# First convolution sums on GpSimd, an earlier gate matrix, and list copies on ScalarE in a fused convolution and two-layer expert kernel

### What does this kernel compute?

```python
# 2 x 3584 tokens, 192 wide. Softmax over 7 taps of each of 8 heads, then a causal convolution:
w = softmax(weight_gen, axis=-1)                     # [B, S, 8, 7]
x = einsum('bshk,bskhg->bshg', w, windows_of(x, 7))  # [7168, 192] after reshaping
# Layer 1: 8 experts, the best two of noisy logits for each token
noisy = x @ w_gate + log1p(exp(x @ w_noise)) * noise
for e in range(8):
    for k in range(2):
        out[mask] += top2_w[mask, k, None] * (relu(x[mask] @ w1[e]) @ w2[e])
# Layer 2: 8 experts, the best one, scaled by its softmax share
idx = argmax(out @ w_gate2); out2[mask] = gate_w[mask, None] * (relu(xe @ w1_2[e]) @ w2_2[e])
```

### Which lines change?

In the second chunk's convolution steps of pass 0 the first of the pairwise sums is made by GpSimd instead of VectorE. In every pass ScalarE copies the row lists, and the per-row scales of the second layer, between its two copies of the turned rows; GpSimd waits for them. ScalarE's expert loop has one body instead of two, choosing the weight buffer by a register. The first gate matrix is multiplied in the middle of the first convolution block; the last staged matrix is fetched ahead of the next expert's weights, and turned ahead of the counts. Side work of steps at or beyond the least number of tiles is done inside the tile when the tile exists. The first rows are turned after the wait for the routing table, and the wait for the end of the stores moves from GpSimd to SyncE.

```diff
@@ -538,18 +533,20 @@
             for e in range(4, 7):
                 stage_w2(e)
             store_block(0, NB - 1)
+            sp.wait_ge(w2_turned_ps, GATES_EARLY + 1)
+            stage_w2(E - 1)
             sp.wait_ge(w_lo_ready, 3)
             load_w1a(0, slice(1, 2))
             load_w1b(0, slice(1, 2))
             load_w2(0, slice(1, 2))
-            sp.wait_ge(w2_turned_ps, 4)
-            stage_w2(7)
             sp.wait_ge(w2_turned_ps, E - 1)
             load_chunk(1)
             load_noise(1)
             for p in range(PASSES):
                 sp.wait_ge(routed, p + 1)
                 experts(p)
+            sp.wait_ge(y_scattered, (first_tile(sp, PASSES - 1) + tile_bounds(sp, PASSES - 1, E - 1)[1] + 1) * SUBS16)
+            sp.sem_inc(results_seen, 1)
 
         @block.gpsimd
         def _(pool):
...
@@ -590,15 +587,6 @@
                         out=row[:, u, 0:XW if p < C else SCALED_W], out_offset=None, in_=x_rows[p],
                         in_offset=bass.IndirectOffsetOnAxis(ap=rows_of[:, u:u + 1], axis=0)).then_inc(rows_loaded, 16)
 
-            def copy_scales(g):
-
-                pool.wait_ge(rows_loaded, (g + 1) * SUBS16)
-                pool.sem_inc(rows_seen, 1)
-                i = nc.s_assert_within(g - g2, 0, 2 * MAXT - 1, skip_runtime_bounds_check_because="the tile is one of the last two passes")
-                nc.gpsimd.tensor_copy(scales[:, bass.ds(i * SUB, SUB)], row[:, :, XW]).then_inc(scales_copied, 1)
-                pool.wait_ge(scales_copied, g + 1)
-                pool.sem_inc(scales_seen, 1)
-
             def lists_ready(p):
 
                 pool.wait_ge(reads_listed, p + 1)
...
@@ -626,30 +614,35 @@
 
                 lists_ready(p + 1)
                 row_free(g0, k)
+                if p == 1:
+                    with pool.If(k + 1 >= n):
+                        pool.wait_ge(scales_copied, g0 + n + 1)
+                        pool.sem_inc(scales_seen, 1)
+                if p == 2:
+                    pool.wait_ge(scales_copied, g0 + k + 2)
+                    pool.sem_inc(scales_seen, 1)
                 read_rows(p + 1, nc.s_assert_within(k + 2 - n, 0, 1, skip_runtime_bounds_check_because="k is one of the last two"),
                           g0 + k + 2)
 
+            def convolve_first_sums(j):
+
+                pool.wait_ge(columns_made, j * 5 + 2)
+                pool.sem_inc(products_seen, 1)
+                nc.gpsimd.tensor_tensor(step_products[:, :, 0:3 * D], step_products[:, :, 0:3 * D], step_products[:, :, 3 * D:6 * D],
+                                        ALU.add).then_inc(columns_made, 1)
+
             def tile(p, g0, n, k):
 
-                if p < C:
-                    pool.sem_inc(scales_copied, 1)
-                if p == 1:
-                    with pool.If(k + 1 >= n):
-                        copy_scales(g0 + n)
-                if p == 2:
-                    copy_scales(g0 + k + 1)
+                if p == 0:
+                    with pool.If(k <= LAST[p]):
+                        convolve_first_sums(k)
                 with pool.If(k + 2 < n):
-                    if p == 3:
-                        copy_scales(g0 + k + 1)
-                    row_free(g0, k)
-                    read_rows(p, nc.s_assert_within(k + 2, 0, MAXT, skip_runtime_bounds_check_because="it is below n"), g0 + k + 2)
+                    pool.wait_ge(read_copied, g0 + k + 2)
+                    pool.sem_inc(read_list_seen, 1)
+                    gather_rows(p, read_now)
                 if p < 2:
                     with pool.Else():
                         read_next_pass(p, g0, n, k)
-                if p == 3:
-                    with pool.Else():
-                        with pool.If(k + 1 < n):
-                            copy_scales(g0 + k + 1)
                 if p == 2:
                     with pool.If(k + 2 >= n):
                         with pool.If(k >= LIST[p] - 1):
...
@@ -674,9 +667,6 @@
                     g2 = pool.snap(g0 + n)
                 with pool.Fori(0, n) as k:
                     tile(p, g0, n, k)
-                if p + 1 == PASSES:
-                    pool.wait_ge(y_scattered, (g0 + n + 1) * SUBS16)
-                    pool.sem_inc(results_seen, 1)
 
         @block.vector
         def _(dve):
...
@@ -958,15 +944,9 @@
                         taps[1][:, bass.ds(t * H, H), :].rearrange("p h k -> p k h").unsqueeze(3).broadcast_to([P, K, H, G]),
                         ALU.mult).then_inc(columns_made, 1)
 
-            def convolve_first_sums(j):
-
-                made, done = step_products(), j * 5
-                dve.wait_ge(columns_made, done + 2)
-                nc.vector.tensor_tensor(made[:, :, 0:3 * D], made[:, :, 0:3 * D], made[:, :, 3 * D:6 * D], ALU.add).then_inc(columns_made, 1)
-
             def convolve_last_sums(j):
 
-                made, done = step_products(), j * 5
+                made, done = step_products, j * 5
                 dve.wait_ge(columns_made, done + 3)
                 nc.vector.tensor_tensor(made[:, :, 0:D], made[:, :, 0:D], made[:, :, D:2 * D], ALU.add).then_inc(columns_made, 1)
                 nc.vector.tensor_tensor(made[:, :, 2 * D:3 * D], made[:, :, 2 * D:3 * D], made[:, :, 6 * D:7 * D], ALU.add)\
...
@@ -1180,18 +1160,25 @@
                         tile(p, g0, n, j, nothing, nothing, nothing)
                 with dve.Fori(FIRST[p], LAST[p] + 1) as j:
                     if p == 0:
-                        tile(p, g0, n, j, convolve_products, convolve_first_sums, convolve_last_sums)
+                        tile(p, g0, n, j, convolve_products, nothing, convolve_last_sums)
                     else:
                         tile(p, g0, n, j, lambda j: combine(p, j), nothing, nothing)
                 for j in range(LAST[p] + 1, LIST[p] + 1):
+                    def in_tile():
+                        tile(p, g0, n, j, lambda j: before_splits(p, j), lambda j: after_splits(p, j), lambda j: before_results(p, j))
+
                     if j < LEAST[p]:
-                        tile(p, g0, n, j, lambda j: before_splits(p, j), lambda j: after_splits(p, j), lambda j: before_results(p, j))
+                        in_tile()
                     else:
-                        before_splits(p, j)
-                        after_splits(p, j)
-                        before_results(p, j)
+                        counted = {name: list(count) for name, (_, count) in signals.items()}
                         with dve.If(n > j):
-                            tile(p, g0, n, j, nothing, nothing, nothing)
+                            in_tile()
+                        for name, (_, count) in signals.items():
+                            count[:] = counted.get(name, [0])
+                        with dve.Else():
+                            before_splits(p, j)
+                            after_splits(p, j)
+                            before_results(p, j)
                 with dve.If(n > LIST[p] + 1):
                     with dve.Fori(LIST[p] + 1, n) as j:
                         tile(p, g0, n, j, nothing, nothing, nothing)
...
@@ -1364,19 +1351,23 @@
             def split_w1a(s, b):
 
                 act.wait_ge(w1a_loaded, (s + 1) * 16)
-                act.activation(w1a_hi[b][:, :], w1a_raw[:, :], ACT.Copy).then_inc(w_hi_ready, 1)
+                act.activation(w1a_hi_both[:, bass.ds(b, 1), :].rearrange("p o f -> p (o f)"), w1a_raw[:, :], ACT.Copy).then_inc(w_hi_ready, 1)
 
             def split_w1b(s, b):
+
                 act.wait_ge(w1b_loaded, (s + 1) * 32)
-                act.activation(w1b_hl[b][:, :], w1b_raw[:, :], ACT.Copy).then_inc(w_hi_ready, 1)
+                act.activation(w1b_hl_both[:, bass.ds(b, 1), :].rearrange("p o f -> p (o f)"), w1b_raw[:, :], ACT.Copy).then_inc(w_hi_ready, 1)
 
             def split_w2(s, b):
+
                 act.wait_ge(w2_loaded, (s + 1) * 16)
-                act.activation(w2_hl[b][:, :, 0:D], w2_raw[:, :, :], ACT.Copy).then_inc(w_hi_ready, 1)
+                hl = w2_hl_both[:, bass.ds(b, 1), :, :].rearrange("p o c d -> p (o c) d")
+                act.activation(hl[:, :, 0:D], w2_raw[:, :, :], ACT.Copy).then_inc(w_hi_ready, 1)
 
             def place_gates(e, b):
 
-                return act.activation(w2_hl[b][:, :, D:DE], w2_gates[:, bass.ds(e, 1), :, :].rearrange("p o c g -> p (o c) g"), ACT.Copy)
+                hl = w2_hl_both[:, bass.ds(b, 1), :, :].rearrange("p o c d -> p (o c) d")
+                return act.activation(hl[:, :, D:DE], w2_gates[:, bass.ds(e, 1), :, :].rearrange("p o c g -> p (o c) g"), ACT.Copy)
 
             def turn_w2(e):
 
...
@@ -1399,9 +1390,15 @@
                     act.wait_ge(gates_in, 1)
                     place_gates(0, 0).then_inc(gates_placed, 1)
 
-            def split_rows(n):
+            def copy_scales(i):
+
+                act.activation(scales[:, bass.ds(i * SUB, SUB)], row[:, :, XW], ACT.Copy).then_inc(scales_copied, 1)
+
+            def split_rows(n, between=None):
```

(62 more changed lines are left out.)

### What did one profiled run look like?

How to read it: one execution, slowest core, us unless ns; L and a number is a source line. 1 busy time by engine, 2 the same in 40 slices (tenths; PEclk the granted TensorE clock), 3 DMA queues, 4 the chain that set the end, 5 groups by cost and what they waited for, 6 DMA issues and landing times.

```text
span 1174.7 us, 29241 instructions
## 1 busy us (share of the span) xinstructions
PE 1085.1 (92%) x7894; PEld 1015.7 (86%) x7895; DVE 797.7 (68%) x1432; ACT 544.2 (46%) x1106; POOL 533.0 (45%) x657
## 2 busy tenths in 40 slices
PE   4998899999999999999999999999989798999995
PEld 3778899889999899999998899898888688899894
DVE  8898799998488655456656764546767765556652
ACT  3344245544534444455555434436654544454542
POOL 1000256565455445445455344445544644555552
PEclk9897799998999999999999999999999989999998
DMA  8449142332332233455543333238844543443510
GB/s 256 115 118 270 32 125 75 107 119 82 99 107 77 89 90 111 120 158 170 168 132 120 85 95 96 89 91 276 238 147 114 140 108 99 138 124 104 148 42 23
DMA packets 105112, 143.77 MB, mean 122 GB/s; under 512 B 27818, under 2 KB 82413, under 8 KB 104812
## 3 DMA queue, kind: packets, MB, share of 16 engines
q1 hardware_dynamic: 85612, 99.74, 29.3%
q0 software_dynamic: 19456, 43.53, 12.7%
HBM read 111.53 MB, written 35.09 MB: 125 GB/s over the span
## 4 chain that ended last, share of the span: by engine, by line
PE 69%; issue 8%; DMA 8%; DVE 7%; POOL 2%; SPq 2%; ACT 2%; DVEq 1%; POOLq 0%; ACTq 0%
PE ps_y L1836 18%; PE ps_y L1837 8%; PE ps_h L1774 7%; PE ps_h L1778 5%; PE ps_h L1781 5%; PE ps_h L1775 5%; PE ps_h L1762 4%; DMA row<-x_rows,read_now 4%; PE ps_h L1604 3%; PE ps_y L1849 2%; DMA w_more<-in_moe_w_dram 2%; PE ps_x L1751 2%; DVE h_lo L1082 2%; PE ps_x L1752 2%; PE ps_route L1708 1%
## 5 line engine op out<-in xcount | busy, mean ns | idle before, releaser
L1836 PE MATMUL ps_y<-w_hl,h_hi 128*128 128x400 f32 (+1 forms) x1344 | 411.2, 368 | 7.0 <-DVE h_lo L1082 5.5
L1082 DVE SCALAR_TENSOR_TENSOR h_lo<-ps_h,h_hi 128x512 fp32r<-128x512 f32 x404 | 259.4, 685 | 165.6 <-ACT h_hi L1473 124.4
L1837 PE MATMUL ps_y<-w_hl,h_lo 128*128 128x200 f32 (+1 forms) x1344 | 341.1, 254 | 0.0
L1473 ACT ACTIVATE h_hi<-ps_h 128x512 fp32r<-128x512 f32 x370 | 202.9, 596 | 223.1 <-PE ps_h L1762 138.6
L589 POOL DMA_INDIRECT row<-x_rows,read_now x200 | 228.6, 1143 | 120.2 <-POOL read_now L581 84.6
L1836 PEld LDWEIGHTS ps_y<-w_hl,h_hi 128*128 128x128 f32 x1344 | 253.3, 188 | 11.1 <-DVE h_lo L1082 8.4
L1837 PEld LDWEIGHTS ps_y<-w_hl,h_lo 128*128 128x128 f32 x1344 | 257.4, 192 | 0.0
L1774 PE MATMUL ps_h<-xa_hi,w1a_hi 128*128 128x256 f32 x672 | 203.0, 302 | 4.1 <-ACT xa_hi L1404 2.0
L1778 PE MATMUL ps_h<-xa_lo,w1a_hi 128*128 128x256 f32 x672 | 190.8, 284 | 1.8 <-DVE xa_lo L1064 1.8
L1775 PE MATMUL ps_h<-xa_hi,w1a_lo 128*128 128x256 f32 x672 | 190.0, 283 | 0.0
L1781 PE MATMUL ps_h<-xb_hh,w1b_hl 128*128 128x256 f32 x672 | 189.4, 282 | 0.0
(11 more groups left out here) (244 smaller groups left out, 1702.4 us busy)
## 6 DMA issues: line engine op xcount, KB each, us to landing
w_raw<-in_moe_w_dram SPq DMA_DIRECT2D x32, 768.0 KB
w1a_raw<-in_moe_w_dram SPq DMA_DIRECT2D x32, 512.0 KB
w1b_raw<-in_moe_w_dram SPq DMA_DIRECT2D x64, 256.0 KB
x_rows<-tok SPq DMA_DIRECT2D x14, 512.0 KB, 3.3
x_rows<-tok SPq DMA_DIRECT2D x28, 256.0 KB
x_pad<-in_x_dram SPq DMA_DIRECT2D x2, 2688.0 KB, 11.4
row<-x_rows,read_now POOLq DMA_INDIRECT x200
x_pad<-y_rows SPq DMA_DIRECT2D x14, 200.0 KB
```

The lines of the kernel that those rows point to most:

```text
L1082: nc.vector.scalar_tensor_tensor(out=h_lo[:, i * GF:(i + 1) * GF, :], in0=ps_h[:, i, :].rearrange("p (f t) -> p f t", f=GF), scalar=0.0, i ...
L1473: act.activation(h_hi[:, i * GF:(i + 1) * GF, :], ps_h[:, i, :].rearrange("p (f t) -> p f t", f=GF), ACT.Relu).then_inc(h_hi_ready, 1)
L1836: nc.tensor.matmul(first, h_hi[:, i, cols], both_w, start=(i == 0), stop=False)
L1837: last = nc.tensor.matmul(second, h_lo[:, i, cols], high_w, start=False, stop=(i == FC - 1))
```

### How fast was the old version?

| what | value |
|---|---|
| median of 3 runs | 1180.05 us (1179.39 to 1181.16) |
| the profiled execution's own time | 1176.46 us |
| span of the profiled execution | 1174.7 us |
| mean granted TensorE clock | 0.968 of full speed |
| TensorE matmul busy | 1085.1 us (92%) |
| VectorE busy | 797.7 us (68%) |
| ScalarE busy | 544.2 us (46%) |
| GpSimd busy | 533.0 us (45%) |
| chain that ended last | TensorE 69%, issue 8%, DMA 8%, VectorE 7%, GpSimd 2% |

### What was predicted before the run?

TensorE was taken to bound most of the kernel, so only its gaps could be won: front 2.5, pass 0 2, lists 3 and pass 2 3 us, sum 10.5 us, taking 1180 to 1170 us, between 1162 and 1179 us.

### Faster or slower?

The edit hardly moved the run time (-0.48%).

The changed kernel took 1175.68 us (median of 12 runs, 1166.95 to 1185.18) against 1179.44 us (median of 12, 1175.03 to 1183.92) for the kernel before. The ratio is 0.9952, with a 95% interval of 0.9929 to 0.9975: faster by 0.48%, about 5.7 us. One slow run of the changed kernel (1185.18 us) is in its median and not in the ratio; the medians lie 3.8 us apart. The profiled execution took 1170.9 us, with a span of 1169.1 us.

A forecast was written before the change was run, and what follows sets the result against it.

The forecast's parts named there:

- 2.5 us in the front: Before pass 0: fetching the last staged matrix earlier removes VectorE's 3.04 us wait for the row search; net 2.5 us.
- 2 us in pass 0: In 14 steps VectorE gives up 1.35 us each, 19 us; 2 us counted of TensorE's missing 7.6 us.
- 3 us from the lists: TensorE's 11.4 us of waits for gathered rows: copies off GpSimd's queue start gathers at most about 1 us earlier; 3 us.
- 3 us in pass 2: At the step listing rows, VectorE's 3.77 us wait ahead of a tile's remainders is covered within the tile; 3 us.
- The strongest case that the prediction set against itself: Pass 0: GpSimd's sum exceeds 4 us or blocks VectorE, 1 us or more a step; about 1185 us; slower: chance 0.09.

### Why was the prediction right in its direction and wrong in most of its parts?

The prediction was 1170 us, between 1162 and 1179 us, from 1180 us, by a sum of four terms: 2.5 us in the front, 2 us in pass 0, 3 us from the lists and 3 us in pass 2. Measured were 1175.68 us against 1179.44 us, by the ratio 0.48% (about 5.7 us of the predicted 10.5 us) faster than before. Direction and range held. Of the four terms one was shown, at about twice its size (pass 2); one had the wrong sign (pass 0), one came to nothing measurable (the lists), and one is open (the front). That the total stayed in the range is in part luck: in the two profiled executions the 6.2 us won in pass 2 outweigh the 4.7 us lost in pass 0.

Stretches are given by tiles, numbered from 0 over all four passes and cut where ScalarE begins the first high part of a tile's rows. The parts of the change were undone one at a time in a copy of the changed kernel that loads each expert's tile bounds one by one; this base ran at 1.0176 (1.0137 to 1.0214) of the kernel before, and the others are compared with it.

**The main cause of the gain is the list step in pass 2, which now lies inside its tile.** The tile in which the lists of pass 3 are made took 16.05 us before and 9.86 us in the changed kernel. With that part alone undone it took 15.78 us against 9.97 us in the base. In all eight traces it took 15.78 us or more where the step stood ahead of the tile, and 9.86 to 11.51 us where it lay inside. The whole kernel's ratio rose from 1.0176 to 1.0222 (1.0184 to 1.0259) with it undone, the right size but with intervals that overlap. With the sum, the list copies and the front's order undone but this part kept, the ratio was 1.0164 (1.0130 to 1.0199), as good as with all of them.

The prediction had the mechanism (VectorE waited for TensorE's row search ahead of the remainders that TensorE waited for) but sized it at 3 us, from VectorE's own wait of 3.77 us. The price is larger, as what stood ahead of the remainders was paid by TensorE: the table, the wait, six list operations. This is TensorE's wait in the kernel before:

```profile
942.23 0.69 PE L1849 MATMUL ps_y<-w_hl,h_hi 128*128 128x384 f32 x1 [4.75 <-DVE h_lo L1082]
```

and these are its windows there (busy time of TensorE, its weight loads, VectorE, ScalarE and GpSimd; then the granted clock):

```profile
935.00:940.00 5.00, 2.49 (x32) 2.29 (x31) 1.18 (x6) 0.90 (x2) 2.23 (x3) 1.00 0.30 66
940.00:945.00 5.00, 2.77 (x11) 2.77 (x12) 3.93 (x7) 0.00 (x0) 0.00 (x0) 0.53 0.00 0
```

The wait is 4.75 us of the 6.2 us. After it had begun, the granted clock fell from 1.00 to 0.50; over the tile it was 0.85, where the changed kernel had 1.00. The same came with the part alone undone (a wait of 4.37 us, 0.84 over the tile). What a clock that low costs in this tile is seen in the kernel with only the list step kept: no wait for remainders, but a wait of 2.46 us for gathered rows just ahead of the tile, a clock of 0.86 over it, and 11.51 us instead of 9.97 us. The two together, 4.75 and 1.5 us, account for the 6.2 us. The row to read was TensorE's wait for the remainders, not VectorE's wait for the search.

**Pass 0: the term of 2 us had the wrong sign.** The step said that VectorE's 1.35 us in each of 14 steps would come off what TensorE waits for. From tile 2 to tile 15 the changed kernel took 152.93 us, and the kernel before 148.27 us. Its granted clock was nearly the same there, 0.96 against 0.97. Two reasons were measured. First, of the 17.5 us of first sums that VectorE gave up in 13 steps, 12.1 us came back in other rows: its weight remainders, with two operands in SBUF, grew from 9.2 to 21.3 us, since they stood still while GpSimd's sum ran. In the changed kernel GpSimd and VectorE show it side by side (start, duration):

```profile
228.60 2.71 POOL L631 TENSOR_TENSOR prod<-prod 128x1152 f32<-128x1152 f32 x1
```

```profile
229.94 2.45 DVE L992 TENSOR_TENSOR w1a_lo<-w1a_raw,w1a_hi 128x1024 f32 x1
232.32 0.41 DVE L1044 TENSOR_TENSOR xa_lo<-ps_x,xa_hi 128x256 fp32r<-128x256 f32 x1
```

GpSimd's sum ends at 231.31 us; VectorE's operation ends 1.08 us later, and it needs 1.22 us alone. The Trainium skill, SBUF — State Buffer, "SBUF: two separate sides", calls this an exclusive lock and not a shared bandwidth: whichever starts first holds the shared ports for its whole instruction. The trace agrees, with 2.45 us for 1.22 us of work. Operations with one operand in PSUM were not slowed: the remainders of h took 679 ns at the median, against 681 ns before.

Second, in tiles without weight remainders the sum had stood in time that VectorE had free. Before, it began while ScalarE was still at the rows' high parts; in the changed kernel VectorE waits for those instead, 12.3 us from 150 to 300 us where it waited 3.3 us. With the sum back on VectorE this wait was 3.5 us; with only the lists back on GpSimd it was still 10.5 us, so it belongs to the sum. A share of busy time of 90% did not mean that this sum was on the path. With the sum back on VectorE tiles 2 to 15 took 150.38 us; in four traces with sum and lists as changed they took 151.85 to 152.93 us, 152.6 us in the mean. With the lists back on GpSimd they took 151.29 us, and with both back (and the front's order as before) 149.09 us. So the sum costs about 2.2 us and the list copies about 1.3 us there, each by two pairs of traces; 0.8 us against the kernel before is left without a cause. How it reached TensorE is seen only in part: from 150 to 300 us its waits for remainders of h (the upward product's result) rose from 6.0 to 7.1 us and for the rows' remainders from nothing to 0.8 us, and waits that the profile puts down to issue from 0.9 to 2.3 us. The strongest case that the prediction set against itself was GpSimd's sum running beyond 4 us or blocking VectorE, at 1 us or more a step. The blocking did happen; the sum ran for 2.69 us, and TensorE lost about 2.2 us in 13 steps, not 1 us in each.

**Lists: the term of 3 us came to nothing that can be measured.** The prediction counted on a gather that starts earlier. Where GpSimd was idle the gather now starts later: 1.5 us after ScalarE begins its first high part, at the median of pass 1, against 1.3 us before. ScalarE's timeline in the changed kernel shows the order:

```profile
764.42 0.39 ACT L1399 ACTIVATE xa_hi<-ps_x 128x256 fp32r<-128x256 f32 x1 [0.45 <-PE ps_x L1767]
764.88 0.20 ACT L1506 ACTIVATE read_now<-read_from 128x2 int32 x1
764.99 0.37 ACT L1402 ACTIVATE xb_hh<-ps_x 128x256 fp32r<-128x256 f32 x1
```

and GpSimd's gather follows at 765.95 us:

```profile
765.95 1.15 POOL L586 DMA_INDIRECT row<-x_rows,read_now  x1 [3.54 <-ACT read_now L1506]
```

The copy is queued behind a high part of 0.39 us and ends at 765.08 us; GpSimd still takes 0.87 us from there to the gather, the same 0.87 us that it took after its own copy (763.86 us, after a copy that ended at 762.99 us). What was saved is the copy, 0.19 us in most tiles of pass 1 (up to 1.12 us in single ones), and what was paid is the place in ScalarE's queue. A gain is seen only in pass 3, where GpSimd had the scales to copy as well: with the copies back on GpSimd tiles 85 to 95 took 100.11 us against 98.73 us in the base, and tiles 33 to 60, in pass 1, 268.10 us against 270.24 us. The ratio was 1.0204 (1.0171 to 1.0237) against 1.0176, within the intervals.

**Front: a term of 2.5 us, open.** The prediction counted on VectorE's wait for the row search going once the last staged matrix came earlier. In the single trace the changed kernel was 4.33 us ahead when tile 0 began, more than the 2.5 us of the prediction, and the named waits did go: TensorE's for the last staged matrix (4.15 us) and VectorE's for the row search (3.04 us); TensorE now waits for VectorE in that search instead, 4.7 us in seven places. But five traces with one and the same front reached tile 0 at 125.94, 126.20, 128.83, 132.04 and 135.21 us, three with the old order at 123.40, 130.53 and 131.43 us, and the kernel with the old order back (1.0158) was not slower than the one with the new order (1.0176). Part of the spread goes with the granted clock. The new order puts the turning of the last matrix ahead of the counts that VectorE waits for. In two traces with this order where the clock was still at 2.4 GHz, VectorE had its counts at 102.53 and 102.24 us; where it had first fallen at 92 or 94 us, only at 108.40 and 111.45 us. The old order shows the same: 102.93 us, and 107.79 us where the clock had first fallen at 94 us. Whether the front's order wins on average was not settled.

The loop with one body, the place where the first rows are turned and the engine that waits for the last stores were not tried by themselves. They are in all the experiments, so what the kernel with only the list step kept holds of the gain may contain a part of theirs. And each of these ratios is known to about 0.4% to either side, nearly as much as the whole gain: it is the tile of the list step, and not the totals, that shows the cause.

### What carries over to other kernels?

Before moving an operation from a busy engine to an idle one, look at which wait follows it: if the engine then waits for a third one, its time was free. And count what the receiving engine blocks: here VectorE's weight remainders, with two operands in SBUF, stood still while GpSimd's sum ran, 12.1 us in all. Side work that waits for TensorE belongs behind the operations for which TensorE itself waits; one such place was worth 6.2 us here, while 17.5 us of busy time taken off VectorE were worth a loss.

### What did the runs show of the hardware that was not expected?

- Loading three bounds one by one with asserted limits, instead of four as one group without asserts, made the changed kernel 1.76% slower than the kernel before instead of 0.48% faster: TensorE's sequencer kept it waiting 27.8 us in 23 places ahead of a tile's first products (0.5 us in the changed kernel), up to 4.0 us at once. Whether the number of loads or the asserts cost it was not tried.
- The granted clock of TensorE fell from 1.00 to 0.50 at 94 us in one trace and only after 105 us in another, in the same code and with TensorE busy throughout up to there. The start of tile 0 differed by as much as 9 us between these traces and others of the same front, more than any part of the change.
